# Splitting weights at other points of the expert loop, and a new order for the first blocks of an MLP

**Profiler page.** How to read it: one execution, slowest core, us unless ns; L and a number is a source line. 1 busy time by engine, 2 the same in 40 slices (tenths; PEclk the granted TensorE clock), 3 DMA queues, 4 the chain that set the end, 5 groups by cost and what they waited for, 6 DMA issues and landing times.

```text
span 756.8 us, 11525 instructions
## 1 busy us (share of the span) xinstructions
PE 733.5 (97%) x4013; PEld 626.1 (83%) x4013; DVE 422.4 (56%) x791; ACT 382.5 (51%) x725; POOL 171.5 (23%) x254
## 2 busy tenths in 40 slices
PE   7899999999999998999999999999999999999995
PEld 5898999988999977788888888778888888888884
DVE  5788788888989876755555554444212212221211
ACT  3878888887788863766665665632101010111111
POOL 6343324434865950000000000005102000020002
PEclk9999999999999999999999999999999999999998
DMA  6883755635658058846544651410001000010001
GB/s 136 180 188 69 159 109 126 137 73 135 168 156 278 32 202 278 300 154 250 206 170 133 244 214 51 161 62 1 1 0 56 0 1 1 0 57 1 0 1 55
DMA packets 58109, 86.03 MB, mean 114 GB/s; under 512 B 29472, under 2 KB 31584, under 8 KB 57536
## 3 DMA queue, kind: packets, MB, share of 16 engines
q1 hardware_dynamic: 51152, 72.43, 33.4%
q0 software_dynamic: 3024, 8.47, 3.1%
q10 hardware_dynamic: 3872, 4.36, 1.8%
HBM read 55.97 MB, written 8.92 MB: 86 GB/s over the span
## 4 chain that ended last, share of the span: by engine, by line
PE 89%; DVE 4%; DMA 2%; ACT 2%; issue 1%; POOL 1%; SPq 0%; DVEq 0%; ACTq 0%; POOLq 0%
PE ps L1070 17%; PE ps L748 14%; PE ps L836 8%; PE ps L1086 6%; PE ps L1088 6%; PE ps L1087 6%; PE ps L808 4%; PE ps L812 4%; PE ps L985 4%; PE ps L987 4%; PE ps L986 4%; PE ps L998 4%; PE ps L999 4%; PE ps L1000 4%; PE ps L823 2%; DMA qn<-in_q 1%
## 5 line engine op out<-in xcount | busy, mean ns | idle before, releaser
L1380 ACT ACTIVATE g<-ps 128x512 f32<-128x512 f32 x48 | 28.8, 599 | 205.7 <-PE ps L1070 205.7
L1806 DVE CAST gt_h<-g 128x512 fp32r<-128x512 f32 x48 | 21.0, 437 | 181.5 <-ACT g L1380 177.8
L1527 DVE TENSOR_TENSOR pt_l<-ps,pt_h 128x384 fp32r<-128x384 f32 x192 | 98.1, 551 | 33.6 <-ACT pt_h L1202 32.9
L1202 ACT CAST pt_h<-ps 128x384 fp32r<-128x384 f32 x192 | 85.0, 487 | 16.0 <-PE ps L748 15.7
L1466 DVE TENSOR_REDUCE nmax<-ps 128x1 f32<-128x768 f32 x96 | 91.1, 949 | 1.5 <-PE ps L863 1.5
L1172 ACT ACTIVATE probs<-ps,nmax 128x768 f32<-128x768 f32 x96 | 88.3, 920 | 5.1 <-DVE nmax L1466 5.1
L748 PE MATMUL ps<-ident,probs 128*128 128x128 f32 x576 | 84.2, 278 | 1.2 <-DVE pt_l L1527 0.8
L748 PEld LDWEIGHTS ps<-ident,probs 128*128 128x128 f32 x576 | 66.3, 141 | 11.4 <-DVE pt_l L1527 6.6
L1070 PE MATMUL ps<-x2t_h,wl 128*128 128x512 f32 x192 | 74.8, 389 | 0.0
L1070 PE MATMUL ps<-x2t_h,wh 128*128 128x512 f32 x192 | 74.7, 389 | 0.0
L1070 PE MATMUL ps<-x2t_l,wh 128*128 128x512 f32 x192 | 74.7, 389 | 0.0
(11 more groups left out here) (234 smaller groups left out, 1495.3 us busy)
## 6 DMA issues: line engine op xcount, KB each, us to landing
raw<-in_moe_w SPq DMA_DIRECT2D x30, 1024.0 KB, 7.0
ka<-hi_t SPq DMA_DIRECT2D x32, 192.0 KB, 3.7
raw<-in_moe_w_in SPq DMA_DIRECT2D x4, 1024.0 KB, 5.7
raw<-in_moe_w_out SPq DMA_DIRECT2D x4, 1024.0 KB, 6.6
xg<-xs ACTq DMA_DIRECT2D x15, 256.0 KB, 4.1
qn<-in_q SPq DMA_DIRECT2D x16, 192.0 KB, 4.3
vn<-in_v SPq DMA_DIRECT2D x8, 384.0 KB, 4.2
qa<-hi_t SPq DMA_DIRECT2D x16, 192.0 KB, 2.6
```

The lines of the kernel that those rows point to most:

```text
L1202: nc.scalar.copy(pt_h[g % 2][:, half * GT:(half + 1) * GT, t3 * P:(t3 + 1) * P], ps[:, 4 + half, 0:GQ].rearrange("p (c n) -> p c n", c=GT) ...
L1527: nc.vector.tensor_tensor(pt_l[g % 2][at_p], ps[:, 4 + half, 0:GQ].rearrange("p (c n) -> p c n", c=GT), pt_h[g % 2][at_p].bitcast(F32), AL ...
```

**Old kernel.**

- median of 3 runs: 757.99 us (756.6 to 758.84)
- profiled execution: 758.61 us, span 756.8 us
- PE busy: 733.5 us (97%)
- DVE busy: 422.4 us (56%)
- ACT busy: 382.5 us (51%)
- POOL busy: 171.5 us (23%)
- chain that ended last: PE 89%, DVE 4%, DMA 2%, ACT 2%

**Reference program.**

```python
# moe: N, D, E, F = 1536, 512, 8, 1024; one expert for each token
e_idx = np.argmax(x @ w_gate, axis=1)
for e in range(E):
    mask = e_idx == e
    h = np.maximum(x[mask] @ w1[e], 0.0)
    out[mask] = gate_w[mask, None] * eom[mask, e, None] * (h @ w2[e])
# mlp: 1536 tokens, d_model 512, d_ff 2048
h = x @ w_in
g = h * (1.0 / (1.0 + np.exp(-1.702 * h)))
return (g @ w_out).astype(np.float32)
```

**Modification.** The instructions are those of before; what moves is where they stand in each engine's program.

- In an expert's first tile (k = 0) all four second-layer pieces of this expert are split, two before the ReLU and two after it, and piece 0 of the next expert's first layer after the turned output. In the second tile (k = 1), or in `first_of_next`, pieces 1 to 3 follow.
- After the loop, TensorE transposes the last hidden half before `down(last, E - 1, 2)`. Ahead of `down(last, E - 1, 4)` stands half of dense block 0 alone; block 1 runs whole, later.
- After the loop, ScalarE and VectorE turn the last hidden half first, then split pieces 0 and 2 of the second half of w_in, then piece 0 of w_out. Pieces 1 and 3 of w_in follow in the MLP, at blocks 1 and 2.
- The activation that loads the Gelu table moves from the end of the loop to the first tile of the first expert.

```diff
@@ TensorE, after the loop
             down(last, E - 1, 0)
             tile_transpose(total)
+            hidden_transpose(last, 1)
             down(last, E - 1, 2)
-            hidden_transpose(last, 1)
@@ TensorE, mlp_group
                 if m == 0:
                     dense(0, 0, 2)
-                    dense(1, 0, 2)
                     down(last, E - 1, 4)
                     down(last, E - 1, 6)
                 dense(0, 0 if m else 2)
                 for f in range(1, FC2):
-                    dense(f, 0 if m or f > 1 else 2)
+                    dense(f)
@@ ScalarE, first tile of the first expert
             split_first(1, 1)
+            nc.scalar.activation(warm[:, 1:2], credit[:, 0:1], ACT.Gelu_apprx_sigmoid)
             tile_high(1)
@@ ScalarE, expert_tile
                 high(p, 1)
                 fetch(region_row_of(g + 1), min(e + 1, E - 1))
-                if k < 2:
-                    split(whose, 0)
-                    split(whose, 1)
+                if k == 0:
+                    split_second(e, 0)
+                    split_second(e, 1)
+                if k == 1:
+                    split_first(e + 1, 1)
+                    split_first(e + 1, 2)
                 relu(g, 0)
-                if k < 2:
-                    split(whose, 2)
+                if k == 0:
+                    split_second(e, 2)
+                    split_second(e, 3)
+                if k == 1:
+                    split_first(e + 1, 3)
                 out_of_expert(p)
                 high(g, 0)
                 row = row_at(p + 1)
                 turned_high(p, row)
-                if k < 2:
-                    split(whose, 3)
+                if k == 0:
+                    split_first(e + 1, 0)
                 relu(g, 1)
                 tile_high(g + 1)
@@ ScalarE, after the loop
             row = row_at(total)
+            high(last, 1)
             split_second(E, 0)
             split_second(E, 2)
-            high(last, 1)
-            split_second(E, 1)
-            split_second(E, 3)
-
-            nc.scalar.activation(warm[:, 1:2], credit[:, 0:1], ACT.Gelu_apprx_sigmoid)
+            split_first(E + 1, 0)
@@ ScalarE, MLP, after Gelu f
-                    if m == 0 and f < 8:
-                        split_first(E + 1, f) if f < 4 else split_second(E + 1, f - 4)
+                    if m == 0 and f in (1, 2):
+                        split_second(E, 2 * f - 1)
+                    if m == 0 and f < 8 and f != 1:
+                        split_first(E + 1, max(f, 1)) if f < 4 else split_second(E + 1, f - 4)
```

More of the change, by code:

```diff
@@ L1052, in _ @@
             total = last + 1
+            tile_transpose(total)
             down(last, E - 1, 0)
-            tile_transpose(total)
+            hidden_transpose(last, 1)
             down(last, E - 1, 2)
-            hidden_transpose(last, 1)
             def mlp_group(m):
@@ L1336, in expert_tile @@
                 g = p + 1
-                split = split_second if k == 0 else split_first
-                whose = e if k == 0 else e + 1
                 high(p, 1)
                 fetch(region_row_of(g + 1), min(e + 1, E - 1))
-                if k < 2:
-                    split(whose, 0)
-                    split(whose, 1)
-                relu(g, 0)
-                if k < 2:
-                    split(whose, 2)
+                if k == 0:
[4 more added lines that the diff above has]
+                    split_first(e + 1, 2)
+                relu(g, 0)
+                if k == 0:
[3 more added lines that the diff above has]
+                    split_first(e + 1, 3)
                 out_of_expert(p)
@@ L1356, in first_of_next @@
             def first_of_next(e):
-                for i in range(4):
+                for i in range(1, 4):
                     split_first(e + 1, i)
@@ L1795, in _ @@
             row = row_at(last + 1)
+            low(last, 1)
             split_second(E, 0, 0)
             split_second(E, 2, 1)
-            low(last, 1)
-            split_second(E, 1, 2)
-            split_second(E, 3, 3)
+            split_first(E + 1, 0)
             for m in range(NMG):
@@ L1810, in _ @@
                         turned_low(last, row, 3)
-                    if m == 0 and f < 8:
-                        split_first(E + 1, f) if f < 4 else split_second(E + 1, f - 4)
+                    if m == 0 and f in (1, 2):
+                        split_second(E, 2 * f - 1, f + 1)
+                    if m == 0 and f < 8 and f != 1:
+                        split_first(E + 1, max(f, 1)) if f < 4 else split_second(E + 1, f - 4)
                 dve.wait_ge(o_free, m + 1)
```

**Predicted.** TensorE was taken to set the end, busy 733.5 us of 756.8, with only its gaps to close. The terms 1.15 + 0.74 + 1.64 = 3.5 us gave 758.0 - 3.5 = 754.5 us, range 753.0 to 756.4.

**After the run.** Faster: a run takes 0.59% less time than it did.

The changed kernel takes 753.3 us (median of 4 runs, 752.81 to 753.35). The kernel before took 757.36 us in the 4 runs compared with it (756.6 to 758.84). The ratio is 0.9941, 95% interval 0.9929 to 0.9953: between 3.6 and 5.4 us faster, with 4.5 us as the middle; the two medians are 4.06 us apart. The prediction was 3.5 us.

The account below looks back on a forecast made before the run.

Parts of the forecast that it names:

- The last hidden half turned first: End of the last expert: TensorE's wait for the last hidden half goes, ready about 0.5 us before use; 0.74 us won.
- The first down block of the MLP: Start of the MLP: the wait for piece 0 of w_out, split only after Gelu 0, goes; 1.64 us won.
- The expert behind one with a single tile: First-layer weights there: each of three remaining pieces comes one piece earlier; 1.15 us won, about 1.5 us stay.
- The load of ScalarE's function table: The 1.28 us table load moves to a stretch where ScalarE is idle and costs nothing.
- The way to the other side: Piece 0 lands late, Gelu 0 or a ReLU waits, some 0.5 us in seven experts: 758.5 to 760 us; slower: 0.05.
- The sum: Three closed TensorE waits together: 1.15 + 0.74 + 1.64 = 3.5 us won.

**Why the prediction was right in direction and too small.**

TensorE is the engine that sets the end, no matmul was removed, and only its standing still could be saved. That was right: its 4013 matmuls stayed, and the kernel went from 757.36 to 753.3 us, ratio 0.9941. **The main cause is that TensorE's two waits between the last expert and the MLP are gone. Together they had cost 3.1 us, not the 2.4 us of idle time that the profile puts beside them.** That is also the step of the prediction that failed: it priced these two waits at the idle time printed beside a matmul, 0.74 and 1.64 us, and gave nothing for what that number leaves out; the runs showed 1.0 and 2.07 us. With the new order at the end alone the kernel took 754.52 us against 757.42 us, and TensorE passed from the expert behind the single tile to the MLP's first down block in 170.53 us instead of 173.6 us.

- *The last hidden half turned first, 0.74 us expected.* The place and the cause were right, the term was mis-sized: 1.0 us. With this part alone (TensorE's transposes of the last tile's rows stand earlier in it too) the kernel took 756.13 us against 757.53 us, and that stretch was 1.0 us shorter. The half was ready 1.2 us before its use, where the prediction had about 0.5 us.
- *The first down block of the MLP, 1.64 us expected.* Again right in cause and mis-sized: about 2.07 us (3.08 less 1.01). Two parts of the change shorten this path. With the last half turned first, finishing dense block 0 before block 1 saved 1.4 us of it, splitting piece 0 of w_out before Gelu 0 saved 1.6 us, and only both together saved all.
- *Why both terms were too small.* The prediction took the idle time printed beside a matmul as the price of the wait. The trace models a matmul of 128x512 as 0.39 us long, but in a full stream the next one starts 0.23 us after it. Idle time is counted from the end of the 0.39 us, so each wait hides 0.16 us more. And behind the first wait the second matmul starts 0.34 us after the first, not 0.23 us. These are the rows of the kernel before (start us, length us, engine, line, what; idle before it):

```profile
483.55 0.39 PE L1070 MATMUL ps<-x2t_h,wh 128*128 128x512 f32 x1
484.68 0.50 PE L985 MATMUL ps<-wh,ht_l 128*128 128x512 f32 x1 [0.74 <-DVE ht_l L1665]
485.02 0.40 PE L986 MATMUL ps<-wl,ht_h 128*128 128x512 f32 x1
...
490.35 0.65 PE L748 MATMUL ps<-ident,y 128*128 128x128 f32 x4
492.65 0.47 PE L1086 MATMUL ps<-wh,gt_l 128*128 128x512 f32 x1 [1.64 <-DVE wl L1708]
```

For the first wait: the matmul before it started at 483.55 us, its successor at 484.68 us, 0.90 us later than in the stream, and the next one lost 0.11 us more; 1.01 us in all where 0.74 us was printed. Ahead of the second wait stand four transposes of 128x128, and the same holds: from their start to the first down matmul it is 2.30 us before and 0.35 us after, so 1.95 us where 1.64 us was printed, and the transposes themselves had started 0.10 us late.
- *The expert behind one with a single tile, 1.15 us expected.* The first layer's weights come in four pieces, and one of them was moved ahead. Right: from the first expert's last hidden transposes to this expert's second layer it was 1.13 us shorter, and with the loop's new order alone the kernel took 756.15 us against 757.42 us. This term came out right because it was priced by when each piece is ready, and not by printed idle time: the printed waits there add up to 1.5 us, but the twelve matmuls ended 2.7 us later than in a full stream. About 1.6 us stay lost, as VectorE needs 1.17 us for a piece that TensorE uses in 0.68 us.
- *The load of ScalarE's function table, nothing expected.* Right: moved alone, it left the time at 756.87 us against 757.42 us, ratio 0.9999 (0.9990 to 1.0008). The Trainium skill's page "ScalarE: Activation LUTs", section "Table sets: the hidden batching unit", says that cheap functions such as ReLU and copy are in every set. The traces agree: there are three table loads in all before and after, at 1.283 us each, although ReLU and copies now run under the Gelu table in nearly all tiles of the experts.
- *The way to the other side, a split that waits for its data and holds up what stands behind it (758.5 to 760 us).* ScalarE did wait 0.76 us for w_out, and it cost nothing, because Gelu 0 was due 2.7 us after that split had ended. In the experts no split of ScalarE waited for its data, and TensorE waited behind no early piece.
- *The sum.* 1.13 + 1.01 + 2.07 = 4.2 us of closed waits, against 3.5 us predicted and 4.5 us measured (3.6 to 5.4). In absolute terms the forecast of 754.5 us was 1.2 us too high, and about half of that is its base: it started from 757.99 us, the median of the first three runs of the kernel before, where four runs gave 757.36 us and the 22 runs of a later comparison 757.42 us. The other half is the size of the gain, 3.5 us against 4.06 us between the medians.

The profiled spans differ by 5.3 us, and 1.2 us of that isn't the change. In the profiled execution of the kernel before, TensorE waited 2.31 us in one piece for the second tile's rows, and its clock fell to 1.2 GHz for about 3.3 us. Two further executions of the same kernel had short waits there, full clock and spans of 755.2 and 755.4 us.

An attempt to win the rest of the loss behind the single tile, with a second piece split ahead, gained 1.15 us there and lost 1.06 us elsewhere, 753.1 us in all: in six experts VectorE delivered the next tile's low part 0.03 us too late, and TensorE lost 0.16 us at each. With that part put first again, the loss was gone and so was most of the gain (0.34 us of it was left), 753.02 us. Neither beats the changed kernel measurably.

**What to carry to other kernels.**

Price a wait of the bounding engine by start times: from the start before the wait to the start after it, less the spacing of the full stream, plus the slow second start. Here that was 0.3 and 0.4 us more than the printed idle time. When work is moved ahead in a helper engine, look for the next result of that engine that the bounding engine takes with little slack; a delay of 0.03 us that no waits view lists can cost five times as much, once in each iteration. And profile the same kernel twice before a difference of one microsecond between two traces is put down to a change.

**What the runs showed of the hardware.**

- In the one execution of the kernel before in which TensorE paused for 2.31 us in one piece, its granted clock fell after the pause: the matmuls started 0.43 us apart eight times, the mean clock of 288 to 291 us was 0.52, and it was back at full speed after 291.5 us. With a pause of 3.56 us made on purpose the clock fell too (0.64 in the mean of 288 to 291 us), and the kernel took 760.78 us against 757.2 us, of which about 1.4 us are matmuls moved behind the pause. In the twelve other traces no wait at that place was longer than 1.64 us, and the clock stayed at 1.00.
- In the experts and the MLP, TensorE starts a matmul of 128x512 in fp32r, each with its own weight load, every 0.23 us at full clock. The Trainium skill's page "TensorE: Matmul & The Clock Gate", section "Back-to-back issue gap", gives the gap of an isolated matmul at full clock as N / 2.4 ns plus 2.5 ns, that is 0.216 us for 512 columns, and about 0.131 us per matmul for a stream in which each has its weight load. The traces agree with neither: 0.23 us is somewhat above the first and far above the second.
- ScalarE's work between 279 and 285 us comes late in every trace but the one that the prediction was made from, by 0.9 to 2.6 us, though what the profile shows it waiting for is done: in one further execution of the kernel before, the hidden transposes had ended by 282 us and their high part started at 283.60 us. It cost TensorE little: in all of these traces but one it still had to wait for the second tile's rows afterwards, by 0.2 us or more, until about 287 us. What holds ScalarE there wasn't tried and stays open.
- In three of the other traces TensorE also waited 0.7 to 0.9 us for the third tile's rows, in the rest not. It makes single spans differ by about 1 us.
